# Windowed attention, soft experts and an output layer on one core: the order of the loads and the first round's code

### What does this kernel compute?

```python
# attention, for each chunk of 32 positions
scores = scale * q_c @ concat(mem_k, k_ctx).T        # 32 x 64
a = softmax(scores); out[chunk] = a @ concat(mem_v, v_ctx)
x = out.transpose(0, 2, 1, 3).reshape(3072, 512)
# mixture of experts: w1 is 8 x 512 x 1024, w2 is 8 x 1024 x 512
logits = x @ phi                                     # 3072 x 32
slot_input = softmax_over_tokens(logits).T @ x       # 32 x 512
for e in range(8):
    slot_out[e] = relu(slot_input[e] @ w1[e]) @ w2[e]
y = softmax_over_slots(logits) @ slot_out            # 3072 x 512
# output layer: w_in is 512 x 1024, w_out is 1024 x 512
h = y @ w_in
solu = h * softmax(h)
out = (solu - mean) / sqrt(var + 1e-6) * g_ln @ w_out
```

### What was edited?

The first round's scores leave the loop and stand as straight code ahead of it; the loop has eight steps instead of nine, with its counts shifted. The 24 pieces are issued in the order 1, 4, 2, 1 over the first four rounds and then 1, 1, 2 in turn (with the list's last entries 1, 2, 1, 2, 1), where they were 2, 1, 2, 1. The last `vW` load is issued after the seventh weight; the eighth weight waits for 15 value products instead of 16. The first half of `w_in` has a place of its own behind the attention buffers' region and is issued after the tenth weight; the second half stays where it was. The buffers of `vW` and `Z` become two tensors each, and the semaphores start from zero instead of from an advance.

```diff
+        vW, Z = (v_even, v_odd), (z_even, z_odd)
...
-        w_in_sb = nc.alloc_sbuf_tensor_at("w_in_sb", [P, DC, F2], F32, offset=A + 2 * SLOT)
+        (w_in0,), _ = layout(BEHIND, [("w_in0", [P, DC, F2 // 2], F32)])
+        w_in_sb = (w_in0, nc.alloc_sbuf_tensor_at("w_in1", [P, DC, F2 // 2], F32, offset=A + 2 * SLOT))
...
+        PIECES_IN = (1, 4, 2, 1, 1, 1, 2, 1, 1, 2, 1, 1, 2, 1, 2, 1)
...
+            def load_w_in(n):
+                cols = slice(n * DC * 512, (n + 1) * DC * 512)
+                sp.dma_start(w_in_sb[n][:].rearrange("p c f -> p (c f)"), w_in[:, cols]).then_inc(win_in[n], 16)
...
             for it in range(G):
                 if it + 2 < G:
                     load_qk(it + 2)
-                if it >= 2:
+                if 2 <= it < G - 1:
                     load_v(it)
-                for _ in range(2 - it % 2):
+                for _ in range(PIECES_IN[it]):
                     load_piece(piece)
                     piece += 1
 
             sp.wait_ge(scored, G)
             load_weight(sp, RS)
+            load_v(G - 1)
+            sp.wait_ge(pv_done, G - 1)
+            load_weight(sp, RS + 1)
             sp.wait_ge(pv_done, G)
-            load_weight(sp, RS + 1)
             load_weight(sp, RS + 2)
             sp.wait_ge(slot_mm, B - 1)
             load_weight(sp, RS + 3)
+            sp.wait_ge(slot_mm, B)
+            load_w_in(0)
...
             sp.wait_ge(w_used, W_IN + 1)
-            for n in range(2):
-                cols = slice(n * 512, (n + 1) * 512)
-                sp.dma_start(w_in_sb[:, :, cols], w_in.rearrange("p (n c f) -> p n c f", n=2, c=DC)[:, n])\
-                    .then_inc(win_in[n], 16)
+            load_w_in(1)
...
-            with pe.Fori(0, 9) as k:
...
+            pe.wait_ge(kw_set, 2)
+            scores(0)
+            pe.wait_ge(fixed_in, 16)
+            pe.wait_ge(kw_set, 4)
+            pe.wait_ge(shifted, 1)
+            with pe.Fori(0, 8) as k:
+
+                q = (k * 15) // 8
+                m = (k * 15 + 6) // 16
+                scores(1)
                 with pe.If(k >= 1):
...
+                    turn_x(0, q + 1, k * 16)
+                    pv(1)
...
+                turn_p(k * 2, 0, m * 4 + 6, m * 2 + 2)
+
+                with pe.If(k < 7):
                     scores(0)
...
+                pv(0)
+                turn_p(k * 2 + 1, 1, m * 4 + 8, m * 2 + 3)
```

More of the change, by code:

```diff
@@ L92, in program @@
         SLOT = 4 * DC * F1
-        (qk, kW, vW, Z, PT), end = layout(A, [
+        (qk, kW, v_even, z_even, v_odd, z_odd, PT), end = layout(A, [
             ("qk", [P, 2, S + KW], F32), ("kW", [P, 2, NC, KEYS], F32),
-            ("vW", [P, 2, NC, D + 1], F32), ("Z", [P, 2, T, 2, KEYS], F32), ("PT", [P, T, P], F32)])
+            ("v_even", [P, NC, D + 1], F32), ("z_even", [P, T, 2, KEYS], F32),
+            ("v_odd", [P, NC, D + 1], F32), ("z_odd", [P, T, 2, KEYS], F32), ("PT", [P, T, P], F32)])
+        vW, Z = (v_even, v_odd), (z_even, z_odd)
         assert end <= A + 3 * SLOT
@@ L107, in program @@
             slots.append(nc.alloc_sbuf_tensor_at(f"slot{RS + n}", [P, DC * F1], F32, offset=A + n * SLOT)[:])
-        (c4, chi, h1z), _ = layout(A + 4 * SLOT, [
+        (c4, chi, h1z), BEHIND = layout(A + 4 * SLOT, [
             ("c4", [P, NT, 4, NS], F32), ("chi", [P, NT, NS], F32R), ("h1z", [P, E, FC1, NS], F32)])
@@ L113, in program @@
             ("Y2", [P, DM], F32), ("soT", [P, DC, NS], F32), ("Mpart", [P, F2], F32), ("ctile", [P, 2, P], F32R)])
-        assert top[0] <= 229344, top[0]
         slot_of = list(range(RS + 4)) + [0, 1, 2, 6, 7, 9]
         W_IN, W_OUT, W_CT = 8, 3, 4
-        w_in_sb = nc.alloc_sbuf_tensor_at("w_in_sb", [P, DC, F2], F32, offset=A + 2 * SLOT)
+        (w_in0,), _ = layout(BEHIND, [("w_in0", [P, DC, F2 // 2], F32)])
+        w_in_sb = (w_in0, nc.alloc_sbuf_tensor_at("w_in1", [P, DC, F2 // 2], F32, offset=A + 2 * SLOT))
         wraw = nc.alloc_sbuf_tensor_at("wraw", [P, FC2, DM], F32, offset=RING + W_OUT * SLOT)
@@ L128, in program @@
         assert used <= RING + W_OUT * SLOT
+        assert top[0] <= 229344, top[0]
         psum = ctx.enter_context(nc.psum_tensor("psum", [P, 8, 512], F32))
@@ L207, in wait_weight @@
                 pe.wait_ge(w_loaded[n], 16)
-        XT_AHEAD, X_AHEAD, P_AHEAD, E_AHEAD, V_AHEAD = 4, 3, 2, 1, 16
         PIECES = RS * DC
+        PIECES_IN = (1, 4, 2, 1, 1, 1, 2, 1, 1, 2, 1, 1, 2, 1, 2, 1)
         ITER = G + 5
@@ L233, in load_v @@
                 wait(sp, pv_done, g - 1)
-                sp.dma_start(vW[:, g % 2].rearrange("p c d -> p (c d)"), v_dram[g]).then_inc(v_in[g % 2], 16)
+                sp.dma_start(vW[g % 2][:].rearrange("p c d -> p (c d)"), v_dram[g]).then_inc(v_in[g % 2], 16)
             def load_piece(i):
@@ L296, in _ @@
         def _(pool):
[L298 to L302, removed]
+            pool.memset(ones[:], 1.0).then_inc(consts_set, 1)
+            pool.memset(cst[:, 0:1], 1e-9).then_inc(xT_out, 1)
             pool.memset(cst[:, 1:2], 1e-6).then_inc(slot_out, 1)
@@ L308, in keep @@
             def keep(g):
-                pool.wait_ge(x_done, g + 1 + X_AHEAD)
+                pool.wait_ge(x_done, g + 1)
                 if g % HP == 0:
@@ L392, in _ @@
                     act.wait_ge(shifted, it + 1)
-                    act.activation(Z[:, it % 2], Z[:, it % 2], ACT.Exp, scale=float(D) ** -0.5).then_inc(exped, 1)
+                    act.activation(Z[it % 2][:], Z[it % 2][:], ACT.Exp, scale=float(D) ** -0.5).then_inc(exped, 1)
                 b = batch_at(it, 4)
@@ L481, in _ @@
                     wait(dve, p_turned, it - 1)
-                    dve.tensor_tensor(Z[:, it % 2].rearrange("q t h k -> q h t k"), s,
+                    dve.tensor_tensor(Z[it % 2][:].rearrange("q t h k -> q h t k"), s,
                                       nmax[:].unsqueeze(3).to_broadcast([P, 2, T, KEYS]), ALU.subtract)\
@@ L677, in logits @@
             def logits(done, p_left):
-                pe.wait_ge(xT_out, done * HP + XT_AHEAD)
+                pe.wait_ge(xT_out, done * HP + 1)
                 pe.wait_ge(p_out, p_left)
@@ L694, in wait_pv @@
             def wait_pv(g, p, loads):
-                pe.wait_ge(p_out, g + 1 + P_AHEAD)
-                pe.wait_ge(v_in[p], loads + V_AHEAD * p)
-                pe.wait_ge(x_done, g + X_AHEAD)
+                pe.wait_ge(p_out, g + 1)
+                pe.wait_ge(v_in[p], loads)
+                wait(pe, x_done, g)
             def pv(p):
@@ L706, in pv @@
                             last = pe.matmul(psum[j * CHUNK:(j + 1) * CHUNK, 4 + hh, t * (D + 1):(t + 1) * (D + 1)],
-                                             PT[rows, t, j * CHUNK:(j + 1) * CHUNK], vW[rows, p, CPT * t + j, :],
+                                             PT[rows, t, j * CHUNK:(j + 1) * CHUNK], vW[p][rows, CPT * t + j, :],
                                              start=True, stop=True, skip_group_check=True)
@@ L713, in turn_logits @@
                 pe.wait_ge(d_exp, done)
-                pe.wait_ge(xT_out, x_left)
+                pe.wait_ge(xT_out, x_left + 1)
                 for i in range(TQ):
@@ L744, in slots_of, with turn_p @@
                 last.then_inc(slot_mm, 1)
-            def turn_p(expected, p, kw_next, shifted_next):
-                pe.wait_ge(exped, expected)
+            def turn_p(g, p, kw_next, shifted_next):
+                pe.wait_ge(exped, g + 1)
                 for t in range(T):
@@ L753, in turn_p @@
                     last = pe.transpose(psum[:, 2 + t // 4, t % 4 * P:(t % 4 + 1) * P],
-                                        Z[:, p, t].rearrange("q h k -> q (h k)"), ident)
+                                        Z[p][:, t].rearrange("q h k -> q (h k)"), ident)
                 last.then_inc(p_turned, 1)
-            with pe.Fori(0, 9) as k:
-                m = (k * 15 + 7) // 16
-                done = (k * 3) // 8
-                with pe.If(k >= 1):
[L762 to L779, removed]
@@ new lines, in _ @@
+            pe.wait_ge(kw_set, 2)
[7 more added lines that the diff above has]
+                scores(1)
+                with pe.If(k >= 1):
+                    with pe.If((k % 2) * 8 + k >= 11):
+                        logits(k // 2, k * 2)
+                    pe.wait_ge(slot_out, k // 4 + (k * 11) // 64 + 1)
+                    pe.wait_ge(xT_out, q)
+                    pe.wait_ge(x_done, q)
+                    turn_x(0, q + 1, k * 16)
+                    pv(1)
+                    with pe.If((k % 2) * 8 + k >= 11):
+                        turn_logits(k // 2, q)
+                turn_p(k * 2, 0, m * 4 + 6, m * 2 + 2)
+                with pe.If(k < 7):
@@ L780, in _ @@
                     scores(0)
                 with pe.If(k >= 1):
[L782 to L795, removed]
+                    pe.wait_ge(xT_out, k * 2)
@@ new lines, in _ @@
+                    pe.wait_ge(x_done, k * 2)
+                    pe.wait_ge(l_out, (k + 1) // 2)
```

(24 more changed lines are left out.)

### What did one profiled run look like?

How to read it: one execution, slowest core, us unless ns; L and a number is a source line. 1 busy time by engine, 2 the same in 40 slices (tenths; PEclk the granted TensorE clock), 3 DMA queues, 4 the chain that set the end, 5 groups by cost and what they waited for, 6 DMA issues and landing times.

```text
span 345.0 us, 11307 instructions
## 1 busy us (share of the span) xinstructions
PE 304.2 (88%) x4642; PEld 224.2 (65%) x4642; DVE 183.1 (53%) x296; ACT 156.4 (45%) x264; POOL 91.7 (27%) x229
## 2 busy tenths in 40 slices
PE   0477779878879999999877999999999999999996
PEld 0365557656656533534456888888888888888884
DVE  0357455455643475001597667656756765666540
ACT  1034326436434411400574575565566556655641
POOL 2323442343221000000031324223422332243230
PEclk9999989999999999999999999999999999999999
DMA  7889999999979999999500100100010011001001
GB/s 299 318 282 362 421 415 363 376 414 382 408 272 343 426 413 408 442 415 400 233 0 2 61 30 30 61 30 30 30 61 30 30 46 45 30 30 61 30 32 61
DMA packets 15471, 70.08 MB, mean 203 GB/s; under 512 B 1632, under 2 KB 1760, under 8 KB 14048
## 3 DMA queue, kind: packets, MB, share of 16 engines
q1 hardware_dynamic: 15456, 69.87, 51.8%
HBM read 63.58 MB, written 6.29 MB: 203 GB/s over the span
## 4 chain that ended last, share of the span: by engine, by line
PE 65%; DMA 15%; issue 6%; DVE 6%; ACT 4%; POOL 4%; POOLq 0%; SPq 0%; ACTq 0%; DVEq 0%
PE psum L936 37%; DMA qk<-in_qk_dram 10%; PE psum L952 6%; DMA w_in_sb<-in_w_in_dram 5%; PE psum L850 4%; PE psum L664 4%; PE psum L917 3%; POOL kW L321 2%; PE psum L672 2%; PE psum L753 2%; PE psum L706 2%; PE psum L887 2%; DVE Wl L598 1%; PE psum L691 1%; ACT e_sb L441 1%
## 5 line engine op out<-in xcount | busy, mean ns | idle before, releaser
L936 PE MATMUL psum<-Wh,utH 128*128 128x512 f32 x192 | 77.1, 401 | 2.7 <-DVE utL L590 2.7
L936 PE MATMUL psum<-Wl,utH 128*128 128x512 f32 x192 | 75.0, 391 | 0.0
L936 PE MATMUL psum<-Wh,utL 128*128 128x512 f32 x192 | 74.7, 389 | 0.0
L590 DVE TENSOR_TENSOR utL<-psum,utH 128x512 fp32r<-128x512 f32 x48 | 33.1, 691 | 52.5 <-ACT utH L457 52.5
L441 ACT ACTIVATE e_sb<-psum,negmax 128x1024 f32<-128x1024 f32 x24 | 26.8, 1117 | 39.2 <-DVE negmax L610 39.2
L936 PEld LDWEIGHTS psum<-Wh,utH 128*128 128x128 f32 x192 | 36.1, 188 | 10.1 <-DVE utL L590 3.6
L936 PEld LDWEIGHTS psum<-Wl,utH 128*128 128x128 f32 x192 | 36.0, 188 | 7.7
L936 PEld LDWEIGHTS psum<-Wh,utL 128*128 128x128 f32 x192 | 36.1, 188 | 6.7
L479 DVE TENSOR_REDUCE nmax<-psum 128x12 f32<-128x768 f32 x16 | 15.3, 958 | 41.4 <-PE psum L664 41.4
L664 PE MATMUL psum<-kW,qk 64*32 64x64 f32 x1536 | 20.4, 246 | 15.2 <-POOL kW L322 8.7
L355 POOL TENSOR_TENSOR st<-ssq,cst 128x1 f32<-128x1 f32 x24 | 4.9, 204 | 103.4 <-ACT junk L461 103.4
(11 more groups left out here) (118 smaller groups left out, 420.6 us busy)
## 6 DMA issues: line engine op xcount, KB each, us to landing
ring<-in_w_dram SPq DMA_DIRECT2D x32, 512.0 KB, 7.8
qk<-in_qk_dram SPq DMA_DIRECT2D x16, 784.0 KB, 7.0
vW<-in_v_dram SPq DMA_DIRECT2D x16, 780.0 KB, 6.3
slot<-in_w_dram SPq DMA_DIRECT2D x6, 2048.0 KB, 12.6
out_dram<-o_sb SPq DMA_DIRECT2D x24, 256.0 KB, 2.0
ring<-in_w_dram SPq DMA_DIRECT2D x1, 2048.0 KB, 15.2
slot<-in_w_dram SPq DMA_DIRECT2D x2, 1024.0 KB, 11.6
w_in_sb<-in_w_in_dram SPq DMA_DIRECT2D x2, 1024.0 KB, 15.4
```

The source lines that it names most:

```text
L590: dve.tensor_tensor(utL[:, pp, cs, :].rearrange("p c t -> p (c t)"), psum[:, 4 + half, :], utH[:, pp, cs, :].bitcast(F32).rearrange("p c t ...
L936: last = pe.matmul(psum[:, 6 + p, :], a[:, p, c, :], w[:, c, :], start=(c == 0 and a is utH and w is Wh), stop=(c == FC2 - 1 and w is Wl))
```

### How long did it take before?

| what | value |
| --- | --- |
| median of 3 runs | 346.49 us |
| profiled execution: its own time | 346.97 us |
| profiled execution: span of the trace | 345.0 us |
| TensorE busy | 304.2 us (88%) |
| VectorE / ScalarE / GpSimd busy | 183.1 / 156.4 / 91.7 us |
| bytes moved | 70.08 MB, mean 203 GB/s over the span |
| chain that ended last: TensorE, DMA, issue | 65%, 15%, 6% |
| of it: `qk` loads, `w_in` loads | 10%, 5% of the span |

### Faster or slower?

Change in run time: +1.6%.

The changed kernel took 352.46 us (median of 4 runs, 351.03 to 352.90) beside 346.06 us before: ratio 1.0157, 95% interval 1.0125 to 1.0188. The profiled execution took 352.39 us with a span of 350.4 us; TensorE was busy 306.4 us (87%) and the DMA moved the same 70.08 MB. The chain of waits now gives 12% of the span to `qk` loads (10% before) and no entry to `w_in` loads (5% before).

What follows compares the result with a forecast made beforehand. Transfers were taken to bound the kernel up to the tile loop, with TensorE alone and unchanged after it. 346.5 - 2.5 - 3.0 = 341.0 us, range 337.5 to 345.0.

Steps and rivals of the forecast that it cites:

- two gains: Stretches before the tile loop where the DMA was not full: 12 to 32 us, 2.5 us; 99 to 106 us, 3.0 us.
- Straight code should give back most of: Between round 0's shifted scores and the next scores: most of TensorE's 2.46 us issue loss returns, bringing group 3's loads early.
- two pieces more in the first two rounds: First two rounds: five pieces issued instead of three; the extra 1.05 MB is 2.5 us at 420 GB/s.
- The hole at 99 to 106 us: DMA at 212 GB/s, a 3.5 us shortfall; letting the seventh weight go first and the eighth earlier gains 3.0 us.
- the premise of the sum: Up to the tile loop transfers bound the kernel: 420 GB/s at share 1.01 in the expert stage.
- half of `w_in` moved ahead adds nothing by itself: Behind the last expert weight one megabyte remains instead of two; this keeps the gains from being lost, adding nothing.
- The way to the other side: Round 1's four pieces delay queries and keys, last v waits behind 2 MB: near 348 us; no separate chance given.

### Why was the prediction wrong?

The forecast was 341.0 us, 5.5 us faster by two gains; the kernel became 1.57% slower, about 5.4 us by the ratio and 6.4 us by the medians.

The main cause is the straight first round. TensorE's code comes by DMA in packets of 16 KB. Before, the loop's first step branched over most of the loop body, which brought three packets by 11 us, while group 0 was still loaded, scored and shifted (until 12.3 us). With straight code nothing branches ahead: no packet lands before 15 us, and the first three are each run into, ahead of the first turns, in the middle of the scores and in the middle of the value product (holes of 4.62, 4.19 and 1.29 us; on the chain of waits 1.75, 4.19 and 1.29 us, 7.2 in sum, where the old loop had a single 2.46 us). The loads of group 5 go out at 31.33 us instead of 25.97. With the loop put back as it was (and with it the semaphores' start), and everything else kept as changed, the kernel took 346.65 us, 0.08% from before (-0.14 to 0.31%).

The holes need partners to reach the end. The straight first round alone took 347.78 us beside 347.02 us: its lag (how much later than before the loads go out) of 2.95 us at group 5 shrinks to 0.5 us at the last v, and the loss of 0.26% (0.00 to 0.53%) is hardly one. With the pieces in the new order the four pieces of round 1 stand between the code packets (the second comes 6.5 us after the first, where it took 4), the lag is 5.0 us, and 0.85% remain at the end. Most of the rest is the last v behind 2 MB: with it alone back in its old place the kernel took 350.67 us, and 1.9 us of the loss were gone.

On this the Trainium skill's page "Runtime: NRT & Kernel Launch", section "Instruction fetch mechanics", says that code is streamed in 16 KiB blocks of 256 instructions by the sequencer's own queue, that crossing a block is mostly hidden, and that a taken branch out of the window forces a fetch, so that kernels prefer unrolled code. The traces agree with the block (16 KB packets; 238 matmul instructions between two cuts), and the first hole stands where the page would have it, behind the branch over the part of the loop body that the first pass leaves out. They differ on the crossings: the second and third holes stand inside runs of equal matmuls without a branch, and TensorE stood still 0.7 to 4.2 us at each of them in the kernels with the straight first round. And it was the branches of the old first step that brought the code early.

Point by point:

- "Straight code should give back most of" the 2.46 us without work ahead of the second scores, and with two pieces more in the first two rounds this counted 2.5 us. The first half came: those 2.46 us became 0.33, and the second scores started 3.8 us earlier. The step that failed is that the code behind them would be there; the third scores ended 3.6 us later than before.
- The hole at 99 to 106 us was counted as 3.0 us. The late loads did fill it (407 GB/s for 212 with these loads changed alone), and that kernel took 347.23 us, 0.32% more than before (0.03 to 0.60%). The step that failed is the premise of the sum, that transfers bound the kernel up to the tile loop, so that a hole filled there is time gained. Between 123 and 149 us the DMA was full, but so was TensorE, 25.39 of 26 us, and the same row that was quoted for its 420 GB/s shows it. The expert products were not waiting for weights; the one wait left was 0.80 us for `w_in`. Against its end stands a last value product 1.0 us later, and the product with `w_in` ended at 166.46 us in the traces with and without the change.
- That half of `w_in` moved ahead adds nothing by itself was in the sum as zero, and no run speaks against it; it wasn't run alone.
- The way to the other side, 348 us because the burst holds back queries and keys and the last v stands behind 2 MB, named two costs that became real only together with the late code: the same burst and order of late loads with the old loop cost 0.08% (-0.14 to 0.31%).

Partly open: why a lag of 3 us is made good in the rounds and one of 5 us is not. The later rounds, with their pieces already issued, may hold too little to load: the DMA was idle for 4% and 10% of 32 to 50 and 50 to 75 us in the changed kernel, and full there with the straight code alone. A second candidate is TensorE's clock. In the three profiles with straight code and new pieces (everything changed; without the late loads; with the last v in its old place) the lag stands at 3.2, 5.2 and 3.9 us at group 10 and at 6.3, 8.3 and 6.8 us at group 11. In between TensorE waits 1.5 to 1.8 us for keys, and the 12 slot products behind that wait take 3.1 to 3.6 us, with the granted clock down to 0.50; with the straight code alone the wait is 0.41 us, the products take 1.92 us, and the lag goes from 1.3 to 1.6 us. With straight code and late loads but the pieces as before, the same comes a batch later: a wait of 2.38 us, products of 3.49 us, and a lag that goes from 1.3 to 4.3 us. The slow products of the kernel without the late loads, and then those with the straight code alone:

```profile
67.21 3.07 PE L735 MATMUL psum<-x_even,ed 128*32 128x512 f32 x12 [0.21 <-issue]
```

```profile
61.98 1.92 PE L735 MATMUL psum<-x_even,ed 128*32 128x512 f32 x12 [0.21 <-issue]
```

The clock is not the whole of the loss: the one run of the changed kernel with a mean granted clock of 1.00 took 351.03 us, where the kernel before never took more than 348.64 us. Both were read from the traces and not tested by a kernel of their own.

### What carries over to other kernels?

Before moving code out of a loop, ask when each block of it is fetched: a first pass through a loop body runs into its code block by block, and whatever was hidden under the first loads may not be any more. A run of equal instructions that is cut in the middle, with the wait put down to "issue", is the mark of it, and the instruction packets of the DMA queues give the times. And where a window shows both the DMA and an engine full, filling a hole in the transfers gains at most the waits on transfers that are still on the chain, here 0.8 us.

### What did the runs show of the hardware?

Where the first pass only branched from block to block, with the DMA at a share of 0.09, two 16 KB code packets ended about 3 us apart. With the same work of TensorE between them, the second packet came about 4 us after the first where the pieces were issued 2, 1 in turn, and about 6.5 us after it with the four pieces, 2 MB, issued in between. After the four packets of the first pass no further one came during the sixteen rounds, so these four at least stay with TensorE.

TensorE's granted clock fell in the rounds. In the changed kernel, after TensorE had stood for 1.80 us until new keys were ready, the 12 slot products of one batch took 3.34 us; the same 12 of another batch took 1.92 us. The timeline, and the windows around it:

```profile
64.25 0.90 PE L758 MATMUL psum<-fixed,z_odd 128*128 128x128 f32 x5 [1.80 <-POOL kW L327]
...
65.23 3.34 PE L738 MATMUL psum<-x_even,ed 128*32 128x512 f32 x12
```

```profile
core 0: us, PE busy (x) PEld busy (x) DVE busy (x) ACT busy (x) POOL busy (x), PEclk, DMA share, GB/s
62.00:64.00 2.00, 0.45 (x22) 0.17 (x3) 1.50 (x4) 0.84 (x1) 1.47 (x2) 1.00 1.02 410
64.00:66.00 2.00, 1.67 (x8) 0.72 (x11) 0.00 (x0) 0.80 (x1) 0.89 (x2) 0.68 1.01 417
66.00:68.00 2.00, 2.00 (x12) 0.38 (x6) 0.00 (x0) 0.01 (x1) 0.35 (x1) 0.50 0.99 408
68.00:70.00 2.00, 1.68 (x101) 1.01 (x96) 0.29 (x1) 0.59 (x1) 1.25 (x2) 0.96 0.39 158
```

The granted clock is 0.50 between 66 and 68 us, the lower of its two levels, 1.2 of 2.4 GHz; the next scores, and with them the next load of queries and keys, come 1.4 us later than they would have at 1.92 us (an estimate from the two durations), and the DMA stands at a share of 0.39 between 68 and 70 us. The clock also goes with the spread of the times: in the twelve timed runs of the kernel with straight code and new pieces but the late loads as before, those with a mean granted clock of 0.998 or more took 348.0 to 348.9 us, and those at 0.985 or less 351.0 to 353.1 us.
